# Copying the transposed queries of attention on VectorE instead of ScalarE

**Trace summary.** The page is one execution under the profiler, slowest core; times in us unless marked ns, Lnnn a source line. Parts: engine busy times, 40 slices in busy tenths (PEclk is TensorE's granted clock), DMA queues, the critical chain, the costliest instruction groups (busy, mean ns, idle before and its releaser), DMA issues.

```text
span 846.0 us, 17493 instructions
## 1 busy us (share of the span) xinstructions
PE 789.8 (93%) x5099; PEld 651.0 (77%) x5100; DVE 428.5 (51%) x1120; ACT 405.6 (48%) x940; POOL 115.2 (14%) x231
## 2 busy tenths in 40 slices
PE   4999998919999999999999999999999999999994
PEld 3676776617888888878878888888899888889994
DVE  2667676587246654657257653434344443443441
ACT  5879997321143653656245543333343342334332
POOL 7233443000111111111110001000100010001001
PEclk9999999958999999999999999999999999999998
DMA  9667775741125455579236211001100000001001
GB/s 194 165 153 175 175 170 171 261 171 38 38 90 196 161 189 170 177 246 300 76 111 196 73 51 38 1 0 51 41 11 25 26 37 0 25 25 50 0 25 38
DMA packets 106965, 87.51 MB, mean 103 GB/s; under 512 B 76532, under 2 KB 77812, under 8 KB 106932
## 3 DMA queue, kind: packets, MB, share of 16 engines
q1 hardware_dynamic: 95492, 68.15, 27.9%
q0 software_dynamic: 7600, 17.31, 6.0%
q10 hardware_dynamic: 3840, 1.62, 0.8%
HBM read 71.59 MB, written 15.20 MB: 103 GB/s over the span
## 4 chain that ended last, share of the span: by engine, by line
PE 83%; ACT 4%; DVE 3%; issue 3%; POOL 3%; DMA 2%; SPq 1%; ACTq 0%; DVEq 0%; POOLq 0%
PE ps L1479 22%; PE ps L1469 22%; PE ps L1405 13%; PE ps L1426 11%; PE ps L1415 2%; PE ps L1188 2%; PE ps L1265 2%; PE ps L1231 1%; PE ps L1260 1%; PE ps L1211 1%; ACT scores L663 1%; PE ps L1313 1%; PE ps L1448 1%; PE ps L1387 1%; ACT weights_hi L673 1%
## 5 line engine op out<-in xcount | busy, mean ns | idle before, releaser
L808 ACT ACTIVATE h_relu<-ps 128x384 f32<-128x384 f32 (+1 forms) x80 | 42.7, 534 | 165.0 <-DVE h_min L1160 165.0
L1469 PE MATMUL ps<-x2T_hi,weights_hi 128*128 128x384 f32 (+1 forms) x320 | 114.8, 359 | 0.0
L1469 PE MATMUL ps<-x2T_lo,weights_hi 128*128 128x384 f32 (+1 forms) x320 | 114.4, 357 | 0.0
L1469 PE MATMUL ps<-x2T_hi,weights_lo 128*128 128x384 f32 (+1 forms) x320 | 114.3, 357 | 0.0
L1479 PE MATMUL ps<-weights_hi,elu_hi 128*128 128x512 f32 x272 | 108.5, 399 | 0.6 <-DVE weights_lo L897 0.6
L1479 PE MATMUL ps<-weights_hi,elu_lo 128*128 128x512 f32 x272 | 107.3, 394 | 0.0
L1479 PE MATMUL ps<-weights_lo,elu_hi 128*128 128x512 f32 x272 | 107.0, 393 | 0.0
L1164 DVE SCALAR_TENSOR_TENSOR h_relu<-h_min,h_relu 128x384 f32<-128x384 f32 (+1 forms) x80 | 49.0, 612 | 90.7 <-ACT h_min L809 90.7
L1160 DVE TENSOR_SCALAR h_min<-ps 128x384 f32<-128x384 f32 (+1 forms) x80 | 48.7, 609 | 73.5 <-PE ps L1469 73.5
L1167 DVE TENSOR_TENSOR elu_lo<-h_relu,elu_hi 128x384 fp32r<-128x384 f32 (+1 forms) x80 | 49.0, 612 | 50.7 <-ACT elu_hi L811 50.7
L811 ACT ACTIVATE elu_hi<-h_relu 128x384 fp32r<-128x384 f32 (+1 forms) x80 | 45.4, 568 | 54.3 <-DVE h_relu L1164 54.3
(11 more groups left out here) (233 smaller groups left out, 1449.2 us busy)
## 6 DMA issues: line engine op xcount, KB each, us to landing
stage_a<-in_moe_w SPq DMA_DIRECT2D x64, 256.0 KB, 3.8
stage_b<-in_moe_w SPq DMA_DIRECT2D x48, 256.0 KB, 4.9
y_sorted<-y_row POOLq DMA_DIRECT2D x20, 256.0 KB, 2.4
x_rows<-x_tiles SPq DMA_DIRECT2D x4, 1024.0 KB
expert_raw<-in_moe_w SPq DMA_DIRECT2D x4, 1024.0 KB, 8.2
q_rows<-in_q_l SPq DMA_DIRECT2D x30, 128.0 KB, 3.0
v_windows<-in_v_l SPq DMA_DIRECT2D x15, 256.0 KB, 3.2
k_rows<-in_k_l SPq DMA_DIRECT2D x28, 128.0 KB, 3.0
```

The lines of the kernel that those rows point to most:

```text
L808: act.activation(rl[:, f % 2, 0:w], bank(U_B[f % 2], w), ACT.Relu).then_inc(s_rl, 1)
L1469: a = pe.matmul(bank(U_B[f % 2], w), wt[:, k * F2 + f * P:k * F2 + (f + 1) * P], x[:, k, 0:w], start=(k == 0 and x is x2h[z] and wt is wh) ...
```

**Starting point.**

| what | value |
|---|---|
| time, median of 3 runs | 844.91 us (843.34 to 847.86) |
| the profiled execution: time, span | 847.44 us, 846.0 us |
| TensorE (PE) busy | 789.8 us, 93% |
| VectorE (DVE) busy | 428.5 us, 51% |
| ScalarE (ACT) busy | 405.6 us, 48% |
| GpSimd (POOL) busy | 115.2 us, 14% |
| 50 to 130 us, DVE idle before L887 | 12.8 us over 20 |
| 50 to 130 us, exponentials L663 | 80 of 418 ns, each with a read of 191 ns |

**Task.**

```python
def _attn_ref(q_l, k_l, v_l, q_g, k_g, v_g):          # (4, 8, 512, 64) and (4, 8, 32, 64)
    k_all = np.concatenate([k_g, k_l], axis=2)
    v_all = np.concatenate([v_g, v_l], axis=2)
    s_g = scale * np.matmul(q_g, k_all.transpose(0, 1, 3, 2))
    out_g = np.matmul(sm(s_g), v_all)                  # sm is a softmax over the last axis
    s_ll = scale * np.matmul(q_l, k_l.transpose(0, 1, 3, 2))
    mask = np.abs(pos[:, None] - pos[None, :]) <= 32
    s_ll = np.where(mask, s_ll, -1000000000.0)
    s_lg = scale * np.matmul(q_l, k_g.transpose(0, 1, 3, 2))
    a_l = sm(np.concatenate([s_lg, s_ll], axis=-1))
    out_l = np.matmul(a_l, v_all)
    return np.concatenate([out_g, out_l], axis=2)

x = attention, rows of 512 (2304 tokens)
x = _moe_ref(x, ...)     # argmax expert of 8: gate * sigmoid * (relu(x @ w1[e]) @ w2[e]), d_ff 1024
return _moe2_ref(x, ...) # elu(x @ w_in) @ w_out, d_ff 2048
```

**Patch.** The copy of the transposed queries from PSUM to `qT` goes from ScalarE's program to VectorE's. It counts on a semaphore of its own, `s_qTc`, and TensorE waits for both counts where it waited for one. On VectorE the copy stands in steps 2 and 4 behind `attn_out` and ahead of `split_lo`; that of the first pair comes ahead of the wait for the mask. The last pass leaves VectorE's loop and is written out without the copies.

```diff
--- before.py
+++ after.py
@@ -277,7 +277,7 @@
         s_v = [sem(f"v_in{z}") for z in range(2)]
         s_vg = [sem(f"v_global_in{z}") for z in range(2)]
         s_ve, s_zeros = sem("v_edges_in"), sem("zeros_ready")
-        s_T, s_Tc = sem("qk_transposed"), sem("qkT_copied")
+        s_T, s_Tc, s_qTc = sem("qk_transposed"), sem("kT_copied"), sem("qT_copied")
         s_S, s_max, s_nb, s_exp = sem("scores"), sem("max_done"), sem("minus_max_done"), sem("exp_done")
         s_P1, s_P2, s_P1c, s_P2c = (sem("probsT1_made"), sem("probsT2_made"), sem("probsT1_copied"),
                                     sem("probsT2_copied"))
@@ -636,8 +636,6 @@
             copy = ACT.Copy
 
             def attn_T(i, z):
-                act.wait_ge(s_T, 3 * i + 1)
-                act.activation(qT[:, z, :], bank(TQ_B), copy).then_inc(s_Tc, 1)
                 act.wait_ge(s_T, 3 * i + 2)
                 keys = bank(TK_B).rearrange("p (j c) -> p j c", j=JT)
                 own, after = SG + WINDOW, SG + WINDOW + QU
@@ -859,6 +857,10 @@
                 dve.wait_ge(s_max, n + 1)
                 dve.tensor_scalar(nb[:, z, c, 0:w], mx[:, z, c, 0:w], -SCALE, None, ALU.mult).then_inc(s_nb, 1)
 
+            def attn_T(i, z):
+                dve.wait_ge(s_T, 3 * i + 1)
+                dve.tensor_copy(qT[:, z, :], bank(TQ_B)).then_inc(s_qTc, 1)
+
             def attn_P2(j, r):
                 dve.wait_ge(s_P2, STEPS * j + (r + 1))
                 if r == GLOBAL:
@@ -896,13 +898,17 @@
                 dve.wait_ge(s_hi, count)
                 dve.tensor_tensor(wl[:, dst], stage[st], wh[:, dst].bitcast(F32), ALU.subtract).then_inc(s_lo, 1)
 
-            def duo(j, first=False):
+            def duo(j, first=False, last=False):
                 for r in range(STEPS):
                     attn_max(j, r)
                     if not (first and r < 2):
                         attn_P2(*earlier(j, r, 2))
                     if not (first and r < 3):
                         attn_out(*earlier(j, r, 3))
+                    if first and r == 0:
+                        attn_T(1, 1)
+                    if (r == 2 or r == 4) and not last:
+                        attn_T(2 * j + (r // 2 + 1), r // 2 - 1)
                     if r == 2 or r == 4:
                         z = r // 2 - 1
                         split_lo(bass.ds((2 * j + z) * PC, PC), z, 2 * j + (z + 1))
@@ -912,11 +918,13 @@
             dve.memset(zeros[:, :], 0.0).then_inc(s_zeros, 1)
             dve.memset(wg[:, :, 2 * E:], 0.0).then_inc(s_wgz, 1)
             dve.memset(yrow[:, :], 0.0).then_inc(s_y, 1)
+            attn_T(0, 0)
             dve.wait_ge(s_mask, 2)
             dve.wait_ge(s_zeros, 1)
             duo(0, first=True)
-            with dve.Fori(1, DUOS) as j:
+            with dve.Fori(1, DUOS - 1) as j:
                 duo(j)
+            duo(DUOS - 1, last=True)
 
             def expert1_lo(n):
 
@@ -1182,7 +1190,8 @@
                 pe.wait_ge(s_qk[z], 16 * QK_DMAS * ((i - z) // 2 + 1) if isinstance(i, int)
                            else 16 * QK_DMAS * ((i - z) // 2) + 16 * QK_DMAS)
                 if z == 1:
-                    pe.wait_ge(s_Tc, 3 * i)
+                    pe.wait_ge(s_Tc, 2 * i)
+                    pe.wait_ge(s_qTc, i)
                 for row, b in ((qrow, TQ_B), (krow, TK_B)):
                     for j in range(QT):
                         m = pe.transpose(bank(b)[:, j * P:(j + 1) * P], row[:, z, j, :, :].rearrange("p h d -> p (h d)"),
@@ -1196,9 +1205,11 @@
             def attn_S(j, r):
                 n = STEPS * j + r
                 if r % 3 == 0:
-                    pe.wait_ge(s_Tc, 6 * j + (r + 3))
+                    pe.wait_ge(s_Tc, 4 * j + (4 if r else 2))
+                    pe.wait_ge(s_qTc, 2 * j + (2 if r else 1))
                 if r == GLOBAL:
-                    pe.wait_ge(s_Tc, 6 * j + 6)
+                    pe.wait_ge(s_Tc, 4 * j + 4)
+                    pe.wait_ge(s_qTc, 2 * j + 2)
                 if not (isinstance(n, int) and n == 0):
                     pe.wait_ge(s_max, n)
                 pe.sem_inc(s_Sgo, 1)
```

**Predicted.** TensorE was taken to pace the attention loop except for one wait on ScalarE; VectorE's later maxima decide, +0.29 us per pass. Six full passes and part of the first add about 1.8 us to 844.91: 846.6 us, range 842.5 to 850.0.

**Outcome.** The edit hardly moved the run time (+0.41%).

| | before | changed |
|---|---|---|
| median time | 846.34 us (843.34 to 852.58, 16 runs) | 849.28 us (846.0 to 852.01, 16 runs) |
| ratio | | 1.0041, 95% interval 1.0025 to 1.0057 |
| traced execution, span | 846.0 us | 849.3 us |
| ScalarE busy | 405.6 us | 399.3 us |
| VectorE busy | 428.5 us | 438.0 us |

The medians are 2.9 us apart. The ratio with its interval, which compares all 16 runs of each kernel, says 0.41% slower, about 3.5 us (2.1 to 4.8 us). The 844.91 us that the prediction started from was a median of three runs; 16 runs give 846.34 us.

A forecast was written before the change was run, and what follows sets the result against it.

The forecast's parts named there:

- the copy overruns the slack of the maxima by 0.45 and 0.54 us: Attention loop, VectorE: each 0.69 us copy delays row maxima having only 0.24 and 0.15 us to spare before TensorE's next scores.
- 0.70 us of it falls into an old wait: Attention loop: the second delay falls into TensorE's existing 0.7 us idle per pass for ScalarE's copy of the transposed probabilities.
- +0.29 us per pass: At the copy of the probabilities, by VectorE's path: 0.45 + 0.54 - 0.70 us, the later path, so it decides.
- ScalarE's relief could win up to 0.58 us per pass by its own path: Attention loop: one copy less before ScalarE's copy of the probabilities wins up to 0.58 of 0.7 us; path sum -0.13 us.
- the late maxima are the only way in which the copy acts: Attention loop: on VectorE's side the sum counted only the delay of row maxima and next scores, +0.29 us per pass.
- nothing behind attention changes, so that the delay is just passed on: After the attention loop: no further change, so the delay of about +1.8 us reaches the end.
- The other side of the forecast: Attention loop: maxima have more slack, TensorE's queue set the starts; only ScalarE's relief counts, 0.5 us in seven passes, 841.5 us.

**Why the prediction was right in the attention loop, and short by the last layer.**

The changed kernel took 849.28 us, the kernel before 846.34 us: 2.9 us by the medians, about 3.5 us by the ratio of 1.0041 (1.0025 to 1.0057). Forecast were 846.6 us, in a range of 842.5 to 850.0 us, from 844.91 us before, a loss of 1.8 us. Of the 2.7 us by which the forecast was short, 1.4 us lie in its start, a median of three runs only. The rest is about the size of a wait in the last layer.

**The main cause.** VectorE has idle time in attention, but none between its write of the output and the next row maxima, which release TensorE's next scores. The copy of the queries was put there, twice per pass, with 0.68 us each, and a pass of the loop grew from 15.90 to 16.22 us. With 0.68 us of idle arithmetic at that place, and the copy left on ScalarE, a pass took 16.42 us; with the copies moved a few instructions ahead, into VectorE's idle time, 15.77 us. So it is the place and not the copy. A second, smaller part is an idle time of TensorE of 0.99 us in the last layer, which goes with the semaphore that the change added.

**That the copy overruns the slack of the maxima by 0.45 and 0.54 us** came out, but by two errors that cancel. The forecast took 0.69 us for the copy and 0.24 and 0.15 us for the slack. The copy puts off what stands behind it by only 0.59 us, from its start to the start of the split. And 0.15 us passed from the last maximum to the scores at every place where TensorE had to wait for it, so that only 0.09 us and nothing were left as slack. That gives 0.50 and 0.59 us, 1.09 us together; measured, the next scores began 0.51 us later, and after the second copy 1.11 us later in all.

**That 0.70 us of it falls into an old wait** for ScalarE's copy of the probabilities, **so that +0.29 us per pass are left:** the result held, +0.32 us, but 0.79 us of the measured 1.11 us were taken up and not 0.70; why is not shown. With the copies behind the split of the weights, where only the maxima are late and no load is waited for, a pass is 16.21 us long.

**That ScalarE's relief could win up to 0.58 us per pass by its own path** did not hold, though this path did not decide the sum. With both copies in VectorE's idle time only 0.1 to 0.2 us per pass were won, and TensorE then waited for a load of the global values. The way there leads from ScalarE's exponentials through GpSimd, which copies the probabilities of the global keys before it issues these loads, and from product to product it was 15.67 us long, a whole pass. The kernel before had already waited for the same load once, for 0.2 us.

**That the late maxima are the only way in which the copy acts** was wrong. What was overlooked is a loop of nearly the length of a pass: split of the weights, SyncE's queue of loads, the windows of the values, TensorE's product, the output, the next split. In the changed kernel it needs 10.05 us from the split to the product; before the change the same distance was 91.15 - 80.87 = 10.28 us, so there were only 0.2 us of slack. With only the first of the two copies moved out of the way, the sum for the maxima gives 15.7 us and 16.23 us were measured; when the split was then put ahead of the remaining copy, the pass fell to 15.80 us. In the changed kernel both ways end at the same 16.2 us, and taking away one alone gives nothing back: the maxima alone hold 16.21 us, the late split alone 16.23 us. That the sum came out right rests on this coincidence as well as on the reading.

**That nothing behind attention changes, so that the delay is just passed on,** was wrong too. In the last layer TensorE stood idle for 0.99 us at a place where it had not waited before, and the stretch between two fixed places there took 82.26 us instead of 80.98. The wait is in the traces of all seven kernels with the second semaphore, the changed one among them, 0.8 to 1.2 us long, and in neither of the two without it. With the copy back on ScalarE and only the semaphore kept, the pass was as before (15.85 us), the wait was there and the ratio was 1.0019 (0.9999 to 1.0040); with only VectorE's last pass written out there was no such wait and the ratio was 0.9981 (0.9949 to 1.0012). The forecast of six passes of 0.29 us and this 1.28 us make 3.0 us, beside 2.9 us between the medians.

What TensorE waits for there stays open. The idle time stands ahead of the first product of the last round of that layer's loop. The instruction queue moved 1 packet in 655 to 845 us without the second semaphore and 10 packets with it, which fits a longer program of TensorE that has to be fetched again in that round. But whose instructions the packets hold is not shown, in none of the seven traces is a packet of that queue under way in the idle time (in the changed kernel none in 679 to 681 us), and no run took the packets away and kept the wait on the semaphore.

**The other side of the forecast,** that TensorE's queue and not the maxima set the starts of the scores and the time falls to 841.5 us, did not come: TensorE waits for the maxima by name, 2.1 us in five passes.

**What to carry to other kernels.**

Before work is moved to an engine with idle time, find where in its program the idle time lies, and put the work there: the same two copies of 0.68 us cost 0.32 us per pass between an output and the next maxima, and nothing ahead of a wait. The gap between the end of one instruction and the start of the one that it releases is not all slack: compare it with the same gap where the second one is known to wait. Then follow each thing that the moved-to engine releases, the loads behind a freed buffer too, for a loop with 0.2 us of slack shows in no list of waits until it is overrun; when two loops are equally long, only removing the work from both brings time back. A semaphore of its own also lengthens the program of the engine that waits, and here an idle time of about 1 us came with it, far from the change.

**What the runs showed of the hardware.**

The size of a load told little of its time: the 256 KB of the windows of the values took 3.0 us from the end of their issue to the landing, a piece of 16 KB from GpSimd's queue 2.2 us and the pieces of 8 KB from the same queue 2.6 us (changed kernel, medians in 50 to 130 us). The Trainium skill, "DMA: Bandwidth & Descriptors", section "Anatomy of one DMA — SWDGE (gpsimd) path", gives a fixed part of about 2.0 us per transfer on that path; the 2.2 us agree with it, and the 2.6 us lie above. In the loop of SyncE's loads the issues ahead of the windows cost more than the load: the queue issued without a break for 5.8 us, from 67.44 to 73.24 us.

From the end of VectorE's last maximum to the start of TensorE's scores that wait for it 0.15 us pass: at the three places between 60 and 110 us of the changed kernel where TensorE stands idle for them, and at all seven such places of the kernel with both copies behind the split of the weights.

With one more wait at a few places of TensorE's program the last layer, 500 us later, had 10 packets of 16 KB in the instruction queue where it had 1, and an idle time of TensorE of 0.8 to 1.2 us, in all seven traces at the same instruction of the loop.
